# A new hand-tuned order for an attention pipeline: every stage's lag from a table, the first weights in quarters, and ScalarE scaling k while it rounds

## The chip, the cores and the metric

The kernel runs on one core of one Trainium2 chip. The metric is the device time of one execution in microseconds (us). A median over several executions is what a version is judged by; the profile comes from one execution of its own.

## What is computed

Three parts follow each other, all in float32:

```python
# attention: 2 batches x 8 heads, 768 rows, head size 64
mask   = bucket(q @ proj) == bucket(k @ proj)          # 6 sign bits
scores = where(mask, (q @ k.T) / 8, -1e9)
attn   = softmax(scores) @ v                            # -> x [1536, 512]
# experts: 4 experts, 512 -> 1024 -> 512
out    = sum_e p[:, e] * (relu(x @ w1[e]) @ w2[e])
# feed-forward: 512 -> 2048 -> 512, g a clamped square of h
y      = g(out @ w_in) @ w_out
```

## The kernel before

**Products in parts.** Each float32 operand is split into a rounded part ("high", type fp32r) and the remainder ("low"), and a product is made of two or three matmuls of such parts. TensorE (PE) makes the matmuls, ScalarE (ACT) rounds the high parts, VectorE (DVE) and GpSimd (POOL) subtract to get the low ones.

**Attention.** There are 16 heads h of 6 query tiles each, so 96 steps i. For each step `score` makes one tile of 128 x 768 scores in four matmuls (L492, L494; the second pair adds the mask, with `km_ops` holding its rows). `find_max` (DVE, L653), `exponentiate` (ACT, L786) and `normalise` (POOL, L893) follow. `turn` transposes four 128 x 128 blocks of the probabilities (L506); `high_turned` (ACT, L797) and `low_turned` (DVE, L662) split them. `attend` multiplies by v in three parts for each half head j (L519); `copy_lowpart` (ACT, L804) and `assemble` (DVE, L671) put the result together, and only then may the next half head's `attend` begin, as both use one bank of PSUM.

**Operands of a head.** SyncE (SP) loads k and q of head h into `kq_raw` (`load_qk`, L401, L402). `scale_k` multiplies the k half by 1/8 in place (POOL, L864; for head 1 DVE, L629). `high_qk` rounds to `kq_hi` (ACT, L777). `low_qk` subtracts, in two halves (POOL, L868; for head 1 DVE, L633). SP moves the parts to where the matmuls want them by DMAs from SBUF to SBUF: `move_high` (L408, L409) and `move_low` (L416 to L419). There is one `kq_raw`, so the load of the next head waits until `move_low` has landed. `project` (PE, L473) and `mask_bits` (DVE, L641) make the mask bits of the coming head in two halves, and `mask_rows` turns them into the rows of `km_ops` (POOL, L874; DVE, L647, for heads 0 and 1); the first score of a head waits for that.

**The order.** Nothing is scheduled by a tool. `attention_order()` gives each stage a time in units of one step, which is its head's or step's number plus a lag written by hand; the sorted list `ORDER` is walked by every engine's program, each taking the stages that are its own. So a lag fixes only which instruction stands before which on one engine. Engines meet by semaphores.

**After the attention.** PE goes through 24 units of weights of 1 MB each, 778.7 us of dense products (L447). Units 0 and 1 are loaded during the attention (`load_unit`) and split (`split_unit`, L754 on ACT, L850 on POOL). Parts of unit 0's first products are made in the tail of the attention (`early_hidden`, with `early_split`).

Of the kernel before, what the change touches and what calls it, by code (L numbers as in the profile page):

```python
# [5 lines left out]
F32 = mybir.dt.float32  # L6
# [10 lines left out]
def build(nc, qT, kT, v, proj, domain_probs, w1, w2, w_in, w_out, identity, flip, gate_dram, out):  # L17
# [30 lines left out]

    def attention_order():
# [5 lines left out]
        for i in range(STEPS):  # L55
            at(i, "score", i)
            at(i + 0.3, "find_max", i)
            at(i + 1.14, "exponentiate", i)
            at(i + (4.1, 3.66, 4.24)[i % HQ], "normalise", i)
        for i in range(0, STEPS, HQ):  # L60
            at(i + 3.2, "find_unmatched", i)
            at(i + 3.3, "add_epsilon", i)
            at(i + 3.62, "invert", i)
        for i in range(0, STEPS, 2):
            for n in range(3):
                u = i // 2 * 3 + n
                at(i + (6.05, 6.83, 7.3)[n], "turn", u)
                at(i + (6.9, 7.61, 7.88)[n], "high_turned", u)
                at(i + (7.13, 7.83, 8.13)[n], "low_turned", u)
        for j in range(2 * HEADS):  # L70
            t = HQ * j
            for part, lag in enumerate((10.79, 11.07, 12.19)):
                at(t + lag, "attend", j, part)
            at(t + 12.86, "copy_lowpart", j)
            at(t + 12.98, "assemble", j)
            if j // 2 % 2:
                at(t + 13.89, "high_x", j)
                at(t + 14.01, "low_x", j)
        for h in range(HEADS):
            t = KT * h  # L80
            if h > 0:
                then = 0.63 if h == 2 else 0
                at(t - 11.32, "load_qk", h)
                at(t - 10.62 + then, "scale_k", h)
                at(t - 9.04 + then, "high_qk", h)
                at(t - 8.54 + then, "move_high", h)
                at(t - 8.9 + then, "low_qk", h, 0)
                at(t - 8.67 + then, "low_qk", h, 1)
                at(t - 6.0 + then, "move_low", h)
            late = 0.8 if h == 1 else 0  # L90
            for half, (lag, then) in enumerate(((-3.66, -3.27), (-2.53, -1.56))):
                at(t + lag + late, "project", h, half)
                at(t + then + late, "mask_bits", h, half)
            at(t - 1.54 + late, "mask_rows", h)
# [879 lines left out]
```

## Time and profile before

| | |
|---|---|
| median of 3 runs | 1044.69 us (1043.06 to 1044.71) |
| the profiled execution, its own time | 1042.86 us |
| its span, first to last instruction | 1040.7 us |
| PE busy | 1018.7 us, 98% of the span |
| DVE, ACT, POOL busy | 473.0, 394.3, 462.5 us |

The span is some 2.2 us shorter than that execution's time, which has a start and an end outside the instructions. The profile counts a matmul as busy from its issue to the end of its passage, and neighbours overlap, so PE shows as busy even where it does not issue at its full rate; its waits are clearer in the rows of PEld, the weight loads. DVE, ACT and POOL are nearly idle over most of the span but full in the first 240 us.

### The profile page before, as it was taken

How to read it: one execution, taken by the hardware profiler on the slowest of the kernel's cores; microseconds unless marked ns; L12 is line 12 of the kernel's file. 1: busy time of each engine (PE TensorE's matmuls, PEld its weight loads, DVE VectorE, ACT ScalarE, POOL GpSimd, SP SyncE). 2: the span in 40 equal slices, each digit the busy share in tenths (PEclk: the TensorE clock that was granted, in tenths of full speed). 3: DMA queues.
4: the chain of work that ended last, by engine and by line, in shares of the span. 5: the costliest groups of instructions: out<-in, count | busy, mean ns of one | idle time of the engine just before them, and what ended most of it. 6: DMA issues, size and time to landing. Idle time of an engine off the chain costs nothing.

```text
span 1040.7 us, 13048 instructions
## 1 busy us (share of the span) xinstructions
PE 1018.7 (98%) x4976; PEld 869.7 (84%) x4976; DVE 473.0 (45%) x726; ACT 394.3 (38%) x758; POOL 462.5 (44%) x437
## 2 busy tenths in 40 slices
PE   5899999999999999999999999999999999999998
PEld 4799999998888888888888888888888888888887
DVE  6799999996222222222222222222375334253342
ACT  4799999996211203112031120311225124051240
POOL 2788888883010351532515326153016327063250
PEclk9999999999999999999999999999999999999999
DMA  5745445420510111011110111001110201101002
GB/s 136 209 128 130 115 121 130 123 61 2 202 41 1 40 41 40 1 41 41 41 34 8 41 40 41 24 17 41 41 41 1 81 1 41 40 1 41 1 21 101
DMA packets 28269, 59.94 MB, mean 58 GB/s; under 512 B 3888, under 2 KB 6576, under 8 KB 28080
## 3 DMA queue, kind: packets, MB, share of 16 engines
q1 hardware_dynamic: 27888, 58.72, 19.3%
q8 instruction: 40, 0.66, 0.3%
q10 hardware_dynamic: 320, 0.39, 0.1%
q14 instruction: 21, 0.17, 0.1%
HBM read 38.24 MB, written 3.17 MB: 40 GB/s over the span
## 4 chain that ended last, share of the span: by engine, by line
PE 86%; POOL 5%; issue 3%; DVE 3%; ACT 2%; DMA 1%; SPq 1%; POOLq 0%; ACTq 0%
PE psum L447 75%; PE psum L519 4%; PE psum L506 3%; POOL probs L893 2%; PE psum L492 2%; PE psum L494 1%; DVE probsT_lo L662 1%; PE psum L473 1%; ACT probs L786 1%; DVE row_negmax L653 1%; ACT probsT_hi L797 1%; DMA kq_raw<-in_qT 1%; POOL km_ops L874 1%; POOL kq_raw L868 1%; POOL kq_raw L864 1%
## 5 line engine op out<-in xcount | busy, mean ns | idle before, releaser
L447 PE MATMUL psum<-x_hi,w_hi 128*128 128x512 f32 (+1 forms) x592 | 227.0, 384 | 0.0
L447 PE MATMUL psum<-x_hi,w_lo 128*128 128x512 f32 (+1 forms) x592 | 226.9, 383 | 0.0
L447 PE MATMUL psum<-x_lo,w_hi 128*128 128x512 f32 (+1 forms) x592 | 226.9, 383 | 0.0
L850 POOL TENSOR_TENSOR w_lo<-w_raw,w_hi 128x512 fp32r<-128x512 f32 x96 | 123.2, 1290 | 221.7 <-ACT w_hi L754 221.7
L830 ACT ACTIVATE h_hi<-psum 128x512 fp32r<-128x512 f32 (+1 forms) x92 | 54.2, 589 | 390.6 <-PE psum L447 390.6
L447 PE MATMUL psum<-h_hi,w_hi 128*128 128x512 f32 x384 | 149.4, 389 | 0.0
L447 PE MATMUL psum<-h_lo,w_hi 128*128 128x512 f32 x384 | 149.4, 389 | 0.0
L447 PE MATMUL psum<-h_hi,w_lo 128*128 128x512 f32 x384 | 149.4, 389 | 0.0
L687 DVE SCALAR_TENSOR_TENSOR h_lo<-psum,h_hi 128x512 fp32r<-128x512 f32 (+1 forms) x92 | 62.6, 680 | 187.5 <-ACT h_hi L830 187.5
L915 POOL TENSOR_TENSOR acc<-acc,tmp 128x512 f32<-128x512 f32 x72 | 93.2, 1294 | 119.2 <-DVE tmp L707 119.2
L447 PEld LDWEIGHTS psum<-x_hi,w_lo 128*128 128x128 f32 x592 | 111.2, 188 | 21.9
L447 PEld LDWEIGHTS psum<-x_hi,w_hi 128*128 128x128 f32 x592 | 111.2, 188 | 21.8
L447 PEld LDWEIGHTS psum<-x_lo,w_hi 128*128 128x128 f32 x592 | 111.2, 188 | 21.7
L908 POOL TENSOR_TENSOR h_lo<-tmp,h_hi 128x512 fp32r<-128x512 f32 x48 | 62.2, 1295 | 138.5 <-ACT h_hi L837 138.5
L707 DVE TENSOR_TENSOR tmp<-psum,gate 128x512 f32<-128x512 f32 x84 | 58.0, 691 | 143.7 <-PE psum L447 143.7
L662 DVE TENSOR_TENSOR probsT_lo<-psum,probsT_hi 128x512 fp32r<-128x512 f32 x144 | 96.4, 688 | 14.3 <-ACT probsT_hi L797 12.3
L893 POOL TENSOR_SCALAR probs<-probs,row_weight,row_even 128x768 f32<-128x768 f32 x96 | 94.2, 985 | 8.7 <-DVE row_weight L658 3.0
L653 DVE TENSOR_REDUCE row_negmax<-psum 128x1 f32<-128x770 f32 x96 | 91.3, 951 | 5.4 <-PE psum L494 5.3
L786 ACT ACTIVATE probs<-psum,row_negmax 128x768 f32<-128x768 f32 x96 | 86.7, 903 | 10.3 <-DVE row_negmax L653 7.5
L506 PE MATMUL psum<-ident,probs 128*128 128x128 f32 x576 | 87.1, 274 | 2.3 <-DVE probsT_lo L662 1.5
L797 ACT ACTIVATE probsT_hi<-psum 128x512 fp32r<-128x512 f32 x144 | 84.2, 601 | 12.9 <-PE psum L506 8.1
L447 PEld LDWEIGHTS psum<-h_lo,w_hi 128*128 128x128 f32 x384 | 72.1, 188 | 15.0
(75 smaller groups left out, 1472.0 us busy)
## 6 DMA issues: line engine op xcount, KB each, us to landing
w_raw<-in_w SPq DMA_DIRECT2D x16, 1024.0 KB, 5.2
w_raw<-in_w_in SPq DMA_DIRECT2D x4, 1024.0 KB, 5.1
w_raw<-in_w_out SPq DMA_DIRECT2D x4, 1024.0 KB, 5.2
v_raw<-in_v SPq DMA_DIRECT2D x16, 192.0 KB, 3.2
gate<-gate_dram SPq DMA_DIRECT2D x1, 3072.0 KB, 9.7
out<-acc SPq DMA_DIRECT2D x12, 256.0 KB, 2.0
kq_raw<-in_kT SPq DMA_DIRECT2D x15, 192.0 KB, 3.1
kq_raw<-in_qT SPq DMA_DIRECT2D x15, 192.0 KB, 3.7
```

The costliest lines, as they stand in the source:

```text
L447: made = e.matmul(psum[:, bank, 0:width], left, right, start=t == 0 and n == 0, stop=t == MT - 1 and n == 2)
L506: made = e.transpose(ps[:, P * n:P * n + P], probs[:, i % PROBS, P * kt:P * kt + P], ident[:])
L653: e.tensor_reduce(row_negmax[:, i:i + 1], psum[:, bank:bank + 2, 0:HALF + 1], AXES.XY, ALU.max, negate=True).then_inc(negmax_done, 1)
L662: e.tensor_tensor(turned_view(u, probsT_lo), turn_psum(("turn", key)), turned_view(u, probsT_hi).bitcast(F32), ALU.subtract).then_inc(turn ...
L687: e.scalar_tensor_tensor(out=lo, in0=ps, scalar=0.0, in1=hi.bitcast(F32), op0=ALU.max, op1=ALU.subtract).then_inc(hidden_low, 1)
L707: e.tensor_tensor(t, ps, gate_view(c, b), ALU.mult).then_inc(gated, 1)
L786: e.activation(probs[:, i % PROBS, :].rearrange("p (a b) -> p a b", a=2), psum[:, bank:bank + 2, 0:HALF], ACT.Exp, bias=row_negmax[:, i:i ...
L797: e.activation(turned_view(u, probsT_hi), turn_psum(("turn", key)), ACT.Copy).then_inc(turned_high, 1)
L850: e.tensor_tensor(w_lo[:, u % 2, t, :], w_raw[:, u % 2, t, :], w_hi[:, u % 2, t, :].bitcast(F32), ALU.subtract).then_inc(w_low_done, 1)
L893: e.tensor_scalar(probs[:, i % PROBS, :], probs[:, i % PROBS, :], row_weight[:, i:i + 1], row_even[:, i:i + 1], ALU.mult, ALU.add).then_in ...
L908: e.tensor_tensor(h_lo[:, b, a, :], tmp[:, tmp_slot(g), :], h_hi[:, b, a, :].bitcast(F32), ALU.subtract).then_inc(g_low, 1)
L915: e.tensor_tensor(piece, piece, tmp[:, tmp_slot(g), :], ALU.add).then_inc(acc_added, 1)
```

## The change

1. The lags come from one table `LAGS`, with different values by parity of a head's half or by position, and so many stages change places. In the steady heads: the last third of `attend` of every even half head (A6_2 below) moves ahead of the next head's first score; the middle third stands directly behind the first in the odd ones; `copy_lowpart` and `assemble` go ahead of `add_epsilon` and `invert`; `high_qk` moves one exponentiation forward on ACT; on POOL both halves of `low_qk` stand together, behind `scale_k`, and the fifth `normalise` of a head stands ahead of `scale_k`. Splits of the first weights are placed at eight times of their own, most of them later. In the tail the first `early_hidden` stands ahead of a half head's `attend` and one `early_split` moves back.
2. Units 0 and 1 are loaded as four DMAs of 256 KB each, spread over `ORDER`, where they were one DMA of 1 MB.
3. `high_qk` scales while it rounds (the activation's scale is the column `kq_scale`) and waits for the load itself; `scale_k` on POOL comes after it and only prepares `low_qk`. For head 1 `scale_k` is gone: the low part is one instruction that scales and subtracts.
4. The projection's two identical pairs of small instructions (rounded part and remainder) become one pair.
5. The order of `mask_rows` against its neighbours on POOL is stated by waits that are worked out from `ORDER`.

```diff
-            at(i, "score", i)
-            at(i + 0.3, "find_max", i)
-            at(i + 1.14, "exponentiate", i)
-            at(i + (4.1, 3.66, 4.24)[i % HQ], "normalise", i)
+            for stage in ("score", "find_max", "exponentiate", "normalise"):
+                at(i + LAGS[stage][i % KT], stage, i)
...
+    LAGS = {'score': [0, 0, 0, 0, 0, 0], 'find_max': [0.3, 0.3, 0.27, 0.3, 0.3, 0.3],
+            'exponentiate': [0.95, 1.14, 1.14, 1.19, 1.14, 1.14],
+            'normalise': [3.89, 3.74, 3.99, 3.89, 2.89, 4.14], ...
+            'attend': [10.79, 11.12, 11.7, 10.79, 10.99, 12.19],
+            'copy_lowpart': [12.24, 12.64], 'assemble': [12.84, 12.84], ...
+            'load_qk': -10.68, 'scale_k': -10.99, 'high_qk': -10.12, 'low_qk': [-9.96, -9.78],
+            'move_high': -6.69, 'move_low': -5.77, ...
+            'first_units': [8.71, 10.83, 14.71, 16.71, 20.71, 22.71, 26.71, 28.71],
+            'split_unit': [17.67, 25.64, 37.02, 49.1, 59.81, 69.26, 77.07, 86.08]}
...
-            for part, lag in enumerate((10.79, 11.07, 12.19)):
-                at(t + lag, "attend", j, part)
-            at(t + 12.86, "copy_lowpart", j)
-            at(t + 12.98, "assemble", j)
...
-                at(t - 11.32, "load_qk", h)
-                at(t - 10.62 + then, "scale_k", h)
-                at(t - 9.04 + then, "high_qk", h)
...
-    EARLY = [(2.0, 7.0), ..., (3.0, 7.01), ...]
+    EARLY = [(1.78, 7.0), ..., (3.0, 8.15), ...]
...
 # sync
+                    u, t = key
+                    e.dma_start(w_raw[:, u, t, :], unit_source(u)[:, t, :]).then_inc(w_loaded[u], 16)
...
 # scalar, high_qk
+                    e.wait_ge(kq_loaded, 32 * h)
-                    e.activation(kq_hi[:], kq_raw[:], ACT.Copy).then_inc(kq_high_done, 1)
+                    e.activation(kq_hi[:], kq_raw[:], ACT.Copy, scale=kq_scale[:]).then_inc(kq_high_done, 1)
...
 # vector, low_qk of head 1
-                    e.tensor_tensor(kq_raw[:, cols], kq_raw[:, cols], kq_hi[:, cols].bitcast(F32), ALU.subtract)
+                    e.scalar_tensor_tensor(out=kq_raw[:, cols], in0=kq_raw[:, cols], scalar=kq_scale[:],
+                                           in1=kq_hi[:, cols].bitcast(F32), op0=ALU.mult, op1=ALU.subtract)
...
 # gpsimd
-                    e.wait_ge(kq_loaded, 32 * key[0])
+                    e.wait_ge(kq_high_done, key[0])
```

On the four engines a steady head (24 to 29) reads as follows; S is a score, T a turn, A5_2 the last third of half head 5's attend, H high_qk, W a weight split.

```
PE before:  S24 T27 A4_2 T28 S25 T29 A5_0 S26 T30 A5_1 proj T31 S27 A5_2 T32 proj S28 T33 A6_0 T34 S29 A6_1 T35 | S30 T36 A6_2
PE after:   S24 T27 T28 S25 T29 A5_0 A5_1 S26 proj T30 T31 S27 A5_2 T32 proj S28 T33 A6_0 T34 S29 A6_1 T35 A6_2 | S30 T36
ACT before: ... high28 high29 exp25 high30 H6 exp26 ...
ACT after:  ... high28 W high29 H6 exp25 high30 exp26 ...
POOL before: norm20 W norm21 scale6 norm22 low6_0 unmatched24 norm23 low6_1 norm24 mask_rows5 norm25
POOL after:  norm21 norm22 scale6 W low6_0 low6_1 norm23 unmatched24 norm24 mask_rows5 norm25
```

On DVE the only change in a steady head is that `assemble` goes ahead of `invert` once.

## Rows read from the trace of the kernel before

**Rows 1.** Windows: stretch, length, busy us of each engine, granted clock, DMA.
```profile
28.00:42.00 14.00, 10.91 (x59) 9.44 (x58) 9.50 (x14) 8.91 (x20) 10.45 (x12) 0.88 0.93 282
42.00:236.00 194.00, 192.15 (x1256) 181.97 (x1255) 182.45 (x287) 180.91 (x388) 167.76 (x194) 1.00 0.45 114
236.00:262.00 26.00, 24.56 (x162) 22.71 (x161) 15.82 (x28) 16.04 (x34) 9.09 (x10) 1.00 0.01 2
262.00:1040.70 778.70, 775.49 (x3450) 643.02 (x3448) 248.03 (x360) 174.75 (x293) 267.39 (x209) 1.00 0.11 38
```

**Rows 2.** Waits of PE's weight loads, 42 to 236 us: total, times, longest.
```profile
PEld psum L492 <- POOL km_ops L874: 2.1, 4, 0.7
PEld psum L506 <- POOL probs L893: 1.1, 3, 0.6
PEld psum L506 <- issue: 1.0, 3, 0.5
PEld psum L519 <- issue: 0.7, 3, 0.3
...
```

**Rows 3.** The same waits in the attention's tail, 236 to 262 us.
```profile
PEld psum L519 <- issue: 1.1, 1, 1.1
PEld psum L519 <- DVE probsT_lo L662: 0.8, 1, 0.8
```

**Rows 4.** Waits of ACT and POOL, 42 to 236 us.
```profile
ACT kq_hi L777 <- POOL kq_raw L864: 3.1, 5, 1.1
...
POOL kq_raw L864 <- DMA kq_raw<-in_qT: 7.8, 8, 1.7
POOL km_ops L874 <- DVE qm_ops L641: 7.8, 10, 2.5
```

**Rows 5.** A steady head's operands on the timeline of POOL and ACT: start, length.
```profile
153.13 1.01 POOL L868 TENSOR_TENSOR kq_raw<-kq_raw,kq_hi 128x384 f32<-128x384 f32 x1
...
161.60 0.92 ACT L786 ACTIVATE probs<-psum,row_negmax 128x768 f32<-128x768 f32 x1
...
162.99 0.90 POOL L864 TENSOR_SCALAR kq_raw<-kq_raw,kq_scale 128x768 f32<-128x768 f32 x1 [0.92 <-DMA kq_raw<-in_qT]
```

**Rows 6.** Head 1's scaling and rounding on the timelines of DVE and ACT.
```profile
9.01 0.62 DVE L629 TENSOR_SCALAR kq_raw<-kq_raw,kq_scale 128x768 f32<-128x768 f32 x1 [1.20 <-DMA kq_raw<-in_qT]
...
9.66 0.84 ACT L777 ACTIVATE kq_hi<-kq_raw 128x768 fp32r<-128x768 f32 x1 [1.57 <-DVE kq_raw L629]
```

**Rows 7.** Heads 2 and 3 at the start, timelines of ACT, POOL, SP and PE.
```profile
19.21 0.90 ACT L786 ACTIVATE probs<-psum,row_negmax 128x768 f32<-128x768 f32 x1 [1.45 <-DVE row_negmax L653]
...
20.42 0.91 POOL L864 TENSOR_SCALAR kq_raw<-kq_raw,kq_scale 128x768 f32<-128x768 f32 x1 [11.66 <-DMA kq_raw<-in_qT]
...
24.55 1.95 POOL L893 TENSOR_SCALAR probs<-probs,row_weight,row_even 128x768 f32<-128x768 f32 x2
...
28.77 0.60 SPq L402 DMA_DIRECT2D kq_raw<-in_qT  x1
29.41 0.59 SPq L379 DMA_DIRECT2D w_raw<-in_w  x1
...
32.85 0.90 POOL L864 TENSOR_SCALAR kq_raw<-kq_raw,kq_scale 128x768 f32<-128x768 f32 x1 [3.00 <-DMA kq_raw<-in_qT]
...
33.78 0.84 ACT L777 ACTIVATE kq_hi<-kq_raw 128x768 fp32r<-128x768 f32 x1 [3.14 <-POOL kq_raw L864]
34.53 0.88 ACT L786 ACTIVATE probs<-psum,row_negmax 128x768 f32<-128x768 f32 x1
...
35.56 0.62 PE L492 MATMUL psum<-k_ops,q_ops 128*128 128x384 f32 x2 [1.79 <-ACT probs L786]
```

**Rows 8.** The page's DMA issues: count, KB each, median us to landing.
```profile
kq_raw<-in_qT SPq DMA_DIRECT2D x15, 192.0 KB, 3.7
```

**Rows 9.** Groups by line, first 250 us: busy, mean ns, idle before.
```profile
L786 ACT ACTIVATE probs<-psum,row_negmax 128x768 f32<-128x768 f32 x96 | 86.7, 903 | 10.3 <-DVE row_negmax L653 7.5 <-PE psum L506 2.6
...
L777 ACT ACTIVATE kq_hi<-kq_raw 128x768 fp32r<-128x768 f32 x15 | 12.9, 859 | 8.8 <-POOL kq_raw L864 7.2 <-DVE kq_raw L629 1.6
```

More of the change, by code:

```diff
@@ L64, in attention_order @@
[L64 to L69, printed above, removed]
+            for stage in ("find_unmatched", "add_epsilon", "invert"):
+                at(i + LAGS[stage][i // HQ % 2], stage, i)
+        for u in range(STEPS * KT // TURN):
+            i = u * TURN / KT
+            for stage in ("turn", "high_turned", "low_turned"):
+                at(i + LAGS[stage][u % (KT * KT // TURN)], stage, u)
@@ L70, in attention_order @@
         for j in range(2 * HEADS):
             t = HQ * j
-            for part, lag in enumerate((10.79, 11.07, 12.19)):
-                at(t + lag, "attend", j, part)
-            at(t + 12.86, "copy_lowpart", j)
-            at(t + 12.98, "assemble", j)
+            for part in range(PARTS):
+                at(t + LAGS["attend"][PARTS * (j % 2) + part], "attend", j, part)
+            for stage in ("copy_lowpart", "assemble"):
+                at(t + LAGS[stage][j % 2], stage, j)
             if j // 2 % 2:
-                at(t + 13.89, "high_x", j)
-                at(t + 14.01, "low_x", j)
+                for stage in ("high_x", "low_x"):
+                    at(t + LAGS[stage][j % 2], stage, j)
@@ L89, in attention_order @@
[L89 to L94, printed above, removed]
-            at(t + 2.62, "load_v", h)
-            at(t + 5.0, "high_v", h)
-            at(t + 5.62, "low_v", h)
+                for n, stage in enumerate(("load_qk", "scale_k", "high_qk", "move_high", "move_low")):
+                    at(t + LAGS[stage] + later[n], stage, h)
@@ new lines, in attention_order @@
+                for half in range(2):
+                    at(t + LAGS["low_qk"][half] + later[5 + half], "low_qk", h, half)
+            for half in range(2):
+                at(t + LAGS["project"][half] + later[7 + half], "project", h, half)
+                at(t + LAGS["mask_bits"][half] + later[9 + half], "mask_bits", h, half)
+            at(t + LAGS["mask_rows"] + later[11], "mask_rows", h)
+            for stage in ("load_v", "high_v", "low_v"):
+                at(t + LAGS[stage], stage, h)
@@ L125, in build @@
     split_place = {k: n for n, k in enumerate(split_order)}
+    on_gpsimd = [(stage, key) for stage, key in ORDER
+                 if stage in ("normalise", "find_unmatched", "low_x", "low_v", "split_unit")
+                 or stage in ("scale_k", "low_qk", "mask_rows") and key[0] > 1]
+    before_mask_rows = {key[0]: on_gpsimd[n - 1] for n, (stage, key) in enumerate(on_gpsimd) if stage == "mask_rows"}
+    after_mask_rows = {on_gpsimd[n + 1]: key[0] for n, (stage, key) in enumerate(on_gpsimd) if stage == "mask_rows"}
+    assert not any(stage == "mask_rows" for stage, _ in before_mask_rows.values())
     EARLY_GROUPS = len(early)
@@ L632, in vector_program @@
                     e.wait_ge(kq_high_done, 1)
-                    e.tensor_tensor(kq_raw[:, cols], kq_raw[:, cols], kq_hi[:, cols].bitcast(F32), ALU.subtract).then_inc(early_low, 1)
+                    e.scalar_tensor_tensor(out=kq_raw[:, cols], in0=kq_raw[:, cols], scalar=kq_scale[:], in1=kq_hi[:, cols].bitcast(F32),
+                                           op0=ALU.mult, op1=ALU.subtract).then_inc(early_low, 1)
                 elif stage == "mask_bits":
```

72 lines of the change are left out of this document (38 added, 34 removed).

## The prediction

> **What bounds the kernel now.** I first cut the span into stages [rows 1]. The dense products after 262 us take 778.7 us with PE busy for 775.5 of them; the change touches nothing there (its units 2 to 23 are loaded and split as before), so at most the first 262 us can move. In these all four engines are full at once: between 42 and 236 us PE is busy 192.2 of 194 us, DVE 182.5, ACT 180.9, POOL 167.8. The 1256 matmuls there, some 92 to a head, give 194 / 1256 x 92 = 14.2 us a head.
>
> Which one ends last is read from waits. PE's weight loads waited 2.1 + 1.1 + 1.0 + 0.7 = 4.9 us in those 194 us [rows 2]; the other engines waited longer (POOL 7.8 us for a load and 7.8 us for mask bits, ACT 3.1 us for POOL's scaling [rows 4]) without PE standing still for all of it. PE issues almost without pause, so in steady heads no order of stages can give back more than about these 5 us. The tail adds 1.1 + 0.8 = 1.9 us [rows 3]. The start is the poorest stage: in 28 to 42 us PE is busy 10.9 of 14 us, and the granted clock is 0.88 on average [rows 1], so TensorE was at the lower of its two levels (1.2 GHz) for 0.24 of that stretch, 3.4 us, at a cost of half of it, 1.7 us. The first score behind head 3's rounding had waited 1.79 us there [rows 7].
>
> **The start, step by step.** Head 1: the scaling on DVE (9.01, 0.62 us) goes, and ACT rounds at once instead of at 9.66 [rows 6], so everything behind it in the chain of operands is 0.6 us earlier. The combined scale and subtract takes the place of a subtract of the same 384 columns; I put nothing for it. The first score gains nothing: DVE now does both low parts ahead of both mask bits, back to back, and ends at the same time. The one pair of small projection instructions in place of two saves some 0.3 us on DVE ahead of the first projection, but the second half's projection waits for other work; nothing on the path.
>
> Head 2: its load lands 0.6 us earlier, at 19.8 instead of 20.4 [rows 7]. ACT now takes head 2's rounding ahead of the third exponentiation, which ran at 19.21. So that one waits until 19.8 + 0.85 = 20.65, a loss of 1.4 us there; the next ones come near their old times again, because ACT has the rounding behind it. POOL: scaling until 21.55, two low parts of 1.01 us [rows 5] until 23.6, where before they ended at 24.55 (the start of the first normalise [rows 7]). That is 0.95 us earlier for normalise, for the first turns and for the operands' moves.
>
> Head 3: the load issued at 28.77 goes out at 27.8. It landed just before 32.85, 4.05 us after its issue, with a weight load of 1 MB issued 0.64 us behind it [rows 7]; its median is 3.7 us [rows 8], and two quarters (512 KB) now stand behind it in place of 2 MB. I take 3.7: landed at 31.5. Rounding starts there and not at 33.78, since POOL's 0.90 us of scaling no longer lies ahead. But it is also one exponentiation earlier on ACT, so the order is rounding to 32.35, an exponentiation of 0.9 us, a half of a turn at 0.5 us, and then the exponentiation that ran at 34.53: it starts at 33.75, 0.8 us earlier. The score of 35.56 and all of PE behind it gain that: **0.8 us**. Bounds: if the load still takes 4.05 us, 0.45; if the lower clock does not come back behind a shorter idle stretch, 1.7 more; if PE, which now waits in one piece of some 2.5 us ahead of the late exponentiation, drops to the lower clock once more than before, 1.7 less.
>
> **The steady heads.** The 2.1 us on `km_ops` [rows 2] are the first score of a head waiting for mask bits and then for POOL's one instruction on them. Now the last third of an even half head's attend stands between the second projection and that score: four matmuls, 0.7 us, as long as the longest of the four waits (0.7). The same third is then missing behind the score, where nothing waited for it. I count all 2.1 as gone. POOL also comes to its place earlier: it waited for loads 7.8 us in 13 heads, 0.6 us each [rows 4], and this wait moves to ACT. Half of the 1.1 us that transposes waited for normalise goes, 0.5. Of the 0.7 us in which attend waited for `assemble`, those of odd half heads go, as copy and assemble now have 1.1 us more: 0.4. The 1.0 us of "issue" stays. Sum 3.0 us. PE running closer to its rate meets DVE sooner, which is busy 94% of the stretch [rows 1]; I put 0.5 us for such new waits: **2.5 us**. Bounds: 0 (DVE or ACT takes over) and 4.9.
>
> Does rounding that early make ACT wait? In the head of [rows 5] the load landed at 162.9, and the exponentiation that the rounding now precedes ran at 161.60, so with the load where it was ACT would stand 1.3 us in every head. The load moves, however, since it hangs on the head before: from the end of the second low part, 154.14, to the next landing are 8.8 us; then rounding 0.85, scaling 0.90, two low parts 2.02 and some 0.2 between them. This loop takes 12.8 us, 1.4 less than a head's 14.2, so the load settles ahead of ACT's turn. I put nothing, and the case that it does not is a rival.
>
> The rounding itself gets a scale from a column where it had a constant. Nearest rows: 859 ns for it, and 903 ns for the exponentiation, which has such a column and reads as many elements [rows 9]: 0 to 0.04 us each, at most 0.7 us over 15 heads, on an engine that is not the bound; nothing. The Trainium skill (ScalarE: Activation LUTs, What ACT_TABLE_LOAD costs) says that each operand of this kind adds about 93 ns, which would be 1.4 us over 15 heads, and 1.4 us off the gain if ACT were the bound. The difference of those two rows, 44 ns, is half of that.
>
> Six more DMA issues of 0.6 us stand on SP's queue, in gaps between a load and the next head's first move; each split now finds its unit complete or waits for four landings, and the first split is 3 steps (7 us) later than before. Nothing.
>
> **The tail.** The 1.1 us wait ahead of an odd half head's attend [rows 3] is now filled: the first `early_hidden`, whose inputs are ready when the last exponentiation is done, stands ahead of it, and the assembly that was waited for goes on meanwhile: **1.1 us**, with 0 and 1.9 as bounds. The 0.8 us in front of the even half head before it stays, since its order is unchanged. The weight splits that moved back lie beside free time of ACT and POOL.
>
> **Sum.** 0.8 + 2.5 + 1.1 = 4.4 us. Against the profiled execution, 1042.9 - 4.4 = 1038.5 (span 1036.3). The median of the runs shown is 1.8 us above that execution, so 1044.7 - 4.4 = 1040.3 us.
>
> **The rivals.**
> A. ACT waits for the load in every head, and it ends **slower**. For it: the landing at 162.9 against 161.60, and a margin of only 1.4 us in the loop, which the v load and the quarters share. It decides from a loop longer than a head: 2.2 us more on its DMAs would make it 15.0, and 0.8 us a head over 13 heads less the start's and tail's 1.9 is +8.5, near 1053; half as much gives 1048. Against it: the same DMAs in the stretch took the median or so.
> B. **Little moves.** DVE (busy 182.5 of 194 us, with short waits between) is as near to its limit as PE, and PE's waits only change their name. Then steady heads give 0.5 instead of 2.5, or the start gives nothing: 1042.5 to 1043.
> C. **The clock.** The stretch at the lower level is gone: 4.4 + 1.7 = 6.1, 1038.6. For it: before, PE stood still several times around it, once for 1.79 us [rows 7], and that wait shrinks. Against it: the earlier wait for head 3's load gets longer in one piece. Its opposite, a second stretch at 1.2 GHz, costs 1.7 and gives 1042. The Trainium skill (TensorE: Matmul & The Clock Gate, What's actually happening) calls the lower level the default, from which activity releases; the 0.88 behind PE's waits agrees with it, and by the page alone a wait in one piece speaks for the second stretch.
> D. The quarters do not help head 3: included in the 0.45 of the start.
>
> **Chances.** Forecast 0.47, C 0.15, its opposite 0.10, B 0.18, A 0.10. The measurement tells about 0.2% (2.1 us) from no change, so faster is below 1042.6 and slower above 1046.8. Faster takes all of C, 0.45 of the forecast's 0.47, 0.06 of the opposite and 0.06 of B: 0.72. Slower takes 0.08 of A and 0.02 of the rest: 0.10. Same: 0.18. The range for 8 in 10 leaves out most of A above and the full bounds below (4.9 and 1.9 with C): 1036.5 to 1044.5. The forecast's own range is 1038.5 to 1042.
>
> **What would show it.** In the profile after: no more wait of `kq_hi` on POOL, and `kq_hi` waiting for the DMA at most in heads 2 and 3; the score near 35.6 at about 34.8; waits of L492's weight loads on `km_ops` from 2.1 to near 0 us; no 1.1 us gap ahead of an attend near 242 us; the dense part as long as before, starting 4 to 5 us earlier. I would be wrong if `kq_hi` waits for its load in steady heads, if DVE's waits vanish while PE's grow, or if the granted clock shows two low stretches.

## The result, and the profile after

The changed kernel took **1034.1 us** (median of 4 runs, 1033.5 to 1035.6) against 1043.9 us (1042.6 to 1044.7) for the kernel before: a ratio of 0.9909, interval 0.9892 to 0.9927. The forecast was 1040.3 us with a range of 1036.5 to 1044.5. The sign was right; the size was not: 9.8 us instead of 4.4. The forecast stood on a median of 1044.7 us for the kernel before, so 0.8 of the 6.2 us between 1040.3 and 1034.1 lie in that base. The profiled execution took 1035.56 us, its span is 1033.9.

The windows of the kernel after, same columns as [rows 1]:

```profile
28.00:42.00 14.00, 12.34 (x71) 11.46 (x70) 10.94 (x16) 10.51 (x23) 10.27 (x14) 0.88 0.72 194
42.00:236.00 194.00, 192.59 (x1280) 187.09 (x1278) 185.94 (x292) 185.02 (x399) 170.00 (x196) 1.00 0.45 119
236.00:262.00 26.00, 26.00 (x160) 23.65 (x159) 11.82 (x21) 11.58 (x25) 7.37 (x8) 1.00 0.12 47
```

In the same 194 us PE now makes 1280 matmuls where it made 1256, and DVE and ACT are 3.5 and 4.1 us busier. The waits of PE's weight loads, 42 to 236 us, then those of 236 to 262 us, beside [rows 2, 3]:

```profile
PEld psum L526 <- DVE probsT_lo L666: 0.9, 1, 0.9
PEld psum L499 <- ACT probs L790: 0.8, 1, 0.8
PEld psum L513 <- issue: 0.5, 1, 0.5
PEld psum L499 <- POOL km_ops L896: 0.2, 1, 0.2
PEld psum L526 <- issue: 0.2, 1, 0.2
```

```profile
PEld psum L526 <- issue: 0.2, 1, 0.2
```

The 2.1 us on `km_ops` are 0.2, the 1.1 us gap near 242 us is gone, and the 0.8 us on `probsT_lo` are still there (0.9; earlier now, so the row falls into the stretch ahead). The waits of ACT and POOL that answer to [rows 4]:

```profile
ACT kq_hi L781 <- DMA kq_raw<-in_qT: 1.2, 1, 1.2
...
POOL km_ops L896 <- DVE qm_ops L645: 7.3, 9, 2.5
...
POOL kq_raw L887 <- ACT kq_hi L781: 2.5, 5, 1.5
```

ACT waited for one load in all steady heads. POOL still waits for DVE's mask bits as it did. Heads 2 and 3 at the start, timelines of ACT, SP and PE (start, length), beside [rows 7]:

```profile
19.05 0.93 ACT L781 ACTIVATE kq_hi<-kq_raw,kq_scale 128x768 fp32r<-128x768 f32 x1 [1.29 <-DMA kq_raw<-in_qT]
...
27.54 0.60 SPq L408 DMA_DIRECT2D kq_raw<-in_qT  x1
...
30.88 0.93 ACT L781 ACTIVATE kq_hi<-kq_raw,kq_scale 128x768 fp32r<-128x768 f32 x1 [1.45 <-DMA kq_raw<-in_qT]
31.72 0.88 ACT L790 ACTIVATE probs<-psum,row_negmax 128x768 f32<-128x768 f32 x1
...
33.07 0.90 ACT L790 ACTIVATE probs<-psum,row_negmax 128x768 f32<-128x768 f32 x1
...
35.22 0.84 PE L499 MATMUL psum<-k_ops,q_ops 128*128 128x384 f32 x2
```

Head 3's load goes out 1.2 us earlier than the 28.77 of before and lands in 3.3 us; the exponentiation that ran at 34.53 runs at 33.07. The score of 35.56 runs at 35.22, slowly (0.84 us for two matmuls that took 0.62): the granted clock shows a second stretch of 3.4 us at 1.2 GHz here.

To see where the time went I cut each trace at the same instructions: the first score (S0), the first score of head 3 (S18), that of head 15 (S90), the last attend, the end. "low" counts the stretches of 3.4 us at 1.2 GHz ahead of the dense part. All but "low" are read from the starts of the matmuls, in us.

| kernel | S0 to S18 | S18 to S90 (a head) | S90 to last attend | to the end | low |
|---|---|---|---|---|---|
| before | 43.1 | 171.7 (14.31) | 32.4 | 780.7 | 1 |
| after | 42.1 | 167.6 (13.97) | 30.6 | 780.9 | 2 |
| after, run again | 41.0 | 166.5 (13.88) | 30.6 | 780.9 | 1 |

So the start gave 1.0 to 2.1 us (0.8 forecast), the steady heads 4.1 to 5.2 (2.5), the tail 1.8 (1.1).

### The profile page after: what moved, and what is told of

It reads as the page before. It is cut to its first block, busy times and chain, and to the rows that moved or that the text cites. A ratio compares the mean times of both kernels' runs of the same rounds, so it can differ in the third digit from the quotient of the medians.

```text
span 1033.9 us, 13051 instructions
## 1 busy us (share of the span) xinstructions
PE 1015.0 (98%) x4976; PEld 872.5 (84%) x4976; DVE 471.4 (46%) x723; ACT 394.1 (38%) x758; POOL 462.7 (45%) x437
## 4 chain that ended last, share of the span: by engine, by line
PE 92%; DMA 2%; POOL 1%; DVE 1%; ACT 1%; issue 1%; SPq 1%; ACTq 0%; POOLq 0%
PE psum L454 76%; PE psum L526 5%; PE psum L513 5%; PE psum L499 2%; PE psum L501 2%; PE psum L480 1%; DMA kq_raw<-in_qT 1%; DMA k_ops<-kq_raw 1%; ACT probs L790 1%; DVE probsT_lo L666 1%; POOL probs L913 1%; DVE row_negmax L657 1%; POOL kq_raw L891 0%; ACT probsT_hi L801 0%; ACT kq_hi L781 0%
## 5 line engine op out<-in xcount | busy, mean ns | idle before, releaser
L454 PEld LDWEIGHTS psum<-h_hi,w_lo 128*128 128x128 f32 x384 | 72.1, 188 | 15.0
```

The lines of the kernel that those rows point to most:

```text
L454: made = e.matmul(psum[:, bank, 0:width], left, right, start=t == 0 and n == 0, stop=t == MT - 1 and n == 2)
```

## The experiments

Each kernel is compared with the kernel before on its own chip. Ratios in the table have 95% intervals of 0.0009 to 0.0016 to either side (`whole_units` and `lags_alone` 0.0021), and 0.001 is about 1 us. A group of old lags in the new table gives the old order only where its neighbours kept their lags; where a run puts a stage at a place that neither kernel has, that is said.

| kernel | median, us | ratio | a steady head | what waited, PE's weight loads, 42 to 236 us |
|---|---|---|---|---|
| after, run again | 1034.9 | 0.9912 | 13.88 | 1.1 us in all |
| `chain_alone` | 1041.7 | 0.9979 | 14.27 | 2.4 `km_ops`, 2.4 `probs` |
| `attend_only` | 1038.6 | 0.9951 | 14.06 | none on `km_ops` |
| `third_moved` | 1037.0 | 0.9940 | 13.95 | none on `km_ops` |
| `copy_only` | 1044.5 | 1.0002 | 14.43 | 2.2 `km_ops`, 2.5 attend on issue |
| `third_back` | 1034.6 | 0.9911 | 13.95 | 0.6 `km_ops` |
| `third_mask` | 1035.9 | 0.9920 | 14.07 | 0.8 `km_ops`, once |
| `copy_behind` | 1034.8 | 0.9918 | 13.95 | 0.8 attend on `probsT_lo`, 0.5 `probs` |
| `copy_far` | 1041.0 | 0.9981 | 14.40 | 7.4 attend on issue |
| `third_copy` | 1042.1 | 0.9985 | 14.49 | 7.5 attend on issue |
| `attend_old` | 1047.9 | 1.0043 | 14.77 | 11.6 attend on issue |
| `operands_old` | 1042.0 | 0.9982 | 14.43 | 7.0 turns on issue |
| `turns_old` | 1051.3 | 1.0075 | 15.06 | 15.4 turns on POOL's `probs` |
| `lags_alone` | 1061.9 | 1.0180 | 15.83 | 24.1 score on ACT's `probs` |
| `tail_old` | 1035.7 | 0.9920 | 13.98 | 0.9 attend on `probsT_lo`, 0.8 `probs` (the late load) |
| `whole_units` | 1038.4 | 0.9947 | 13.87 | 2.6 `probs`, once |
| `start_a` | 1034.1 | 0.9908 | 13.96 | 0.9 attend on `probsT_lo`, 0.8 `probs` (the late load) |
| `start_b` | 1035.4 | 0.9919 | 13.88 | 0.9 attend on `probsT_lo` |

**The same kernel again, and one late load.** 

> The changed kernel unchanged, a second time, as the base for the others. If the profiled execution of the changed kernel (1035.6 us) had a chance loss of 1.3 us where one head's load came late, this one shows none or another and its span is near 1032. If that loss belongs to the order, it comes again at the same head, near 171 us.

Measured 1034.9 us (1033.4 to 1035.1); the profiled execution was 2.2 us shorter than the first. Half of that is one head, which took 15.19 us in the first and 13.98 in the second, where all twelve took 13.75 to 13.98. Its operands in the first trace: SP's timeline, the landing times of the moves issued in 161 to 164 us (last column), and ACT.

```profile
163.53 0.60 SPq L425 DMA_DIRECT2D km_ops<-kq_hi  x1
167.06 0.49 SPq L407 DMA_DIRECT2D kq_raw<-in_kT  x1
```

```profile
k_ops<-kq_raw SPq DMA_DIRECT2D x1, 192.0 KB, 4.8
```

```profile
171.04 0.94 ACT L781 ACTIVATE kq_hi<-kq_raw,kq_scale 128x768 fp32r<-128x768 f32 x1 [1.18 <-DMA kq_raw<-in_qT]
```

And in the second:

```profile
162.58 0.60 SPq L425 DMA_DIRECT2D km_ops<-kq_hi  x1
164.43 0.49 SPq L407 DMA_DIRECT2D kq_raw<-in_kT  x1
```

```profile
k_ops<-kq_raw SPq DMA_DIRECT2D x1, 192.0 KB, 3.1
```

One `move_low` took 4.8 us instead of 3.1, so the next load could only be issued 3.5 us behind the last move instead of 1.85, and ACT, whose rounding has been moved forward, stood 1.2 us. The traces of `start_a`, `tail_old` and `third_mask` show the same at the same head; `third_back`, `copy_behind` and `start_b` don't. It is rival A in miniature: ACT stands 1.0 to 1.3 us, once.

The trace shows what is different at a late move. A 16 KB packet that the profile calls "instruction" runs beside it; the queues of the first trace in 163 to 165 us:

```profile
q8 instruction: 1, 0.02, 3.4%
```

It starts 1.86 us behind the issue of the late move; in the second trace the packet comes 2.6 us behind, when the move has all but landed. Over all 20 traces this kind of move (`k_ops<-kq_raw`) was issued 220 times in 55 to 225 us. 15 took more than 3.4 us, and all 15 had such a packet starting between 0.25 us ahead of their issue and 2.0 us behind it; none of the other 205 had one there. No run moves the packet, so this is read from the traces alone. A late move costs only where ACT has no slack: the second trace has one too, of 4.9 us at 91.3 us, and ACT waited 0.01 us there.

**The change in two halves.** `chain_alone` keeps the old order and the whole units, and takes the new scaling and the one projection pair:

```diff
+ # scalar: e.activation(kq_hi, kq_raw, Copy, scale=kq_scale)
+ LAGS: all old, but 'scale_k': -8.95        # behind high_qk, ahead of low_qk
```

> The kernel before with part 3 and 4 alone (ScalarE scales while it rounds, one pair of projection instructions); GpSimd's scaling stands directly ahead of the low parts, all else in the old order. Theory 1: 1042 to 1043.5, a gain of the 0.8 us at the start and little more. Theory 2: 1036 to 1038.

`lags_alone` is the reverse: the new order with POOL (DVE for head 1) scaling first, and whole units. 

> The new table of lags, but the weights as whole units and k scaled by GpSimd ahead of ScalarE's rounding (by VectorE for head 1), as before. Theory 1 (the order is what gives the gain: PE's waits at a head's first score and ahead of attend go away by what stands between them): 1036 to 1038, 6 to 8 of the 9.8 us. Theory 2 (the gain is the shorter way from load to rounding, by which ScalarE and GpSimd stop waiting): 1041 to 1044, as rounding stands earlier on ScalarE and now waits for GpSimd's scaling in every head.

The chain alone, with whole units, is worth 0.2% (1 to 3 us by its interval). Its trace shows a gain and a loss at the start. The first score of head 2 (S12) comes 26.5 us behind S0 instead of 29.2, but from there to S18 are 17.9 us instead of 13.8, as ACT stood for head 4's load:

```profile
48.40 0.94 ACT L781 ACTIVATE kq_hi<-kq_raw,kq_scale 128x768 fp32r<-128x768 f32 x1 [2.55 <-DMA kq_raw<-in_qT]
```

`attend_only`, `copy_only` and `third_moved` show the same (26.5 to 27.0 us, then 16.6 to 18.8, ACT standing 2.9 to 3.6); the kernel before does not. What this load waited for is told at the quarters. Chain and quarters in the old order were not run together. The lags alone, also with whole units, cost 18 us: ACT's early rounding now waits for POOL's scaling. One of PE's two largest waits in the first, and its largest in the second:

```profile
PEld psum L499 <- POOL km_ops L896: 2.4, 7, 0.5
```

```profile
PEld psum L500 <- ACT probs L794: 24.1, 12, 4.6
```

So this order cannot be had without the chain.

**The third of attend, undone from the new side.** My main step for the steady heads was that the even half head's last third, ahead of the next head's first score, covers the wait on `km_ops`.

```diff
-'attend': [10.79, 11.12, 11.7, 10.79, 10.99, 12.19]
+'attend': [10.79, 11.12, 12.19, 10.79, 10.99, 12.19]     # third_back
```

> The changed kernel with one thing undone, on TensorE's queue alone: the last third of an even half head's attend stands behind the next head's first score again (the lag 12.19 in place of 11.70), while copy_lowpart and assemble keep their new, earlier places. If it is the 0.7 us that this third puts between the second projection and the first score, PE's waits for km_ops come back, 0 to 0.3 us a head: 1036 to 1038. If it is the way from attend over copy and assemble to the next attend, the third is 0.35 us (four score matmuls' half) to 0.7 us later for it, every head loses that at its next attend: 1038 to 1042.

Little was lost: 1034.6 us, 13.95 a head instead of 13.88, with one wait of 0.6 us on `km_ops`, and a tail 0.8 us longer; the median shows neither. (The third stands directly behind the score; in the kernel before one turn stood between.) And `third_mask`, which also takes back the lags of the masks (`'mask_bits': [-3.27, -1.56], 'mask_rows': -1.54`, and `project`):

> The changed kernel with the even half head's last third back behind the score (as in third_back) and the old lags of mask_bits, mask_rows and project, which puts mask_rows behind invert on DVE again. Theory 3 (the wait on km_ops is closed twice in the changed kernel, by PE's order and by DVE's earlier masks, so that third_back alone showed nothing): the waits of the score's weight loads on km_ops come back, 1 to 2.4 us over the steady heads, a head takes 14.0 to 14.15 us, the median is 1036 to 1038. Theory 4 (the place of the third is worth nothing once the operands come early, whatever the masks do): as third_back, 13.9 a head and a median of 1034 to 1035.

13.80 to 13.96 us in every head but the one with the late load (16.06). This run does not decide between theories 3 and 4: those lags change no place in any steady head on any engine, only one on DVE for head 1 at the start, and the masks of a steady head stand in one order on DVE before and after the change. It is `third_back` a second time. Both together say that in the new order the third's place is worth about 1 us at most in the steady heads.

**The same third from the old side.** `third_moved` is `chain_alone` with the new lags of `attend`, `copy_lowpart` and `assemble`; `attend_only` has those of `attend` alone, `copy_only` those of the other two.

> The other way round: the old order with ScalarE scaling while it rounds (the kernel that took 1041.7) and only the new lags of attend, copy_lowpart and assemble. If these alone carry the steady heads to PE's own rate (13.87 us a head), it comes to 1036 to 1037 with the tail's wait left. If the places of rounding, scaling and normalise are needed too, it stays at 1039 to 1041.

> The chain_alone kernel (old order, ACT scales k while it rounds) with one more thing: the new lags of attend alone. Only PE's queue differs: in even half heads the last third of attend stands ahead of the next head's first score, and an odd half head's middle third stands one place earlier. Theory 1 (the third ahead of the score covers the wait on km_ops): the waits of the score's weight loads on POOL's km_ops, 2.4 us in 7 waits of chain_alone, go to near 0, a steady head falls from 14.27 to 13.95 us as in third_moved, the median is near 1037. Theory 2 (ACT's copy of the low part, which frees PE's psum and lets DVE assemble early, brings it): a head stays at 14.2 to 14.3, the median near 1041.5.

> The chain_alone kernel with the new lags of copy_lowpart and assemble alone; by the order of the queues only ACT's differs, with the copy one place earlier in even half heads, ahead of add_epsilon. Theory 1: nothing, 14.2 to 14.3 us a head and a median near 1041.5; somewhat slower if ACT waits there for an attend that PE has not yet done. Theory 2: 13.95 us a head and near 1037.

Here the step does what the prediction said: from `chain_alone` to `attend_only` the 2.4 us on `km_ops` vanish, a head falls by 0.21 us (2.5 us over 12) and the ratio by 0.0028 (2.9 us). The copy is worth another 1.1 us on top of it, and costs 2.4 us without it: ACT then reaches the copy before PE has made the third (eight waits of attend, 2.5 us). ACT's longest wait in `copy_only`, then the waits of `attend_only`'s weight loads, which have no row for `km_ops`:

```profile
ACT attn_lowpart L808 <- PE psum L526: 8.1, 14, 1.1
```

```profile
PEld psum L499 <- ACT probs L790: 2.2, 1, 2.2
PEld psum L513 <- issue: 1.9, 3, 0.9
PEld psum L526 <- issue: 1.2, 5, 0.3
...
```

So the wait on `km_ops` is closed by the third in the old order and by something else in the new. The traces show what: POOL comes in time. Head 8 in the kernel before, where DVE's mask bits were ready at 126.49, and in `third_back`, where they were at 122.18:

```profile
126.35 0.98 POOL L893 TENSOR_SCALAR probs<-probs,row_weight,row_even 128x768 f32<-128x768 f32 x1
127.50 0.83 POOL L874 TENSOR_SCALAR km_ops<-qm_ops 12x768 fp32r<-12x768 f32 x1 [0.16 <-POOL probs L893]
```

```profile
122.27 0.83 POOL L896 TENSOR_SCALAR km_ops<-qm_ops 12x768 fp32r<-12x768 f32 x1 [0.65 <-DVE qm_ops L645]
```

In the kernel before POOL ended `mask_rows` 1.3 to 1.8 us behind the mask bits in heads 4, 8 and 13 and 0.9 us behind in the others (the fourth wait, in head 5, came with mask bits 0.5 us late); in `third_back` 0.9 to 1.05 in all heads but 12, where the one wait is. Which of POOL's moved stages (normalise, low parts, splits) does it was not separated.

**ACT's copy.** `copy_behind` puts the copy behind `add_epsilon` and assemble behind `invert` (`'copy_lowpart': [12.45, 12.64], 'invert': [3.67, 3.8]`); `copy_far` puts it one place further, behind the next `high_turned` (`[12.86, 12.64]`); `third_copy` is `copy_far` with the third back as well; `attend_old` has all old lags of attend, copy and assemble.

> The changed kernel with only ScalarE's copy_lowpart behind add_epsilon again in every even half head and VectorE's assemble behind invert. TensorE's queue is the changed one. Theory 1b (the way from an attend's end over copy and assemble to the next attend sets the steady heads): TensorE waits for assemble again, 0.2 to 0.4 us a head, S18 to S90 169 to 171 us, time 1036.5 to 1039. Rival (what counts is how far TensorE runs ahead of the others, and copy and assemble have slack in the new order): within 0.7 us of 1034.8.

> The changed kernel with ACT's copy of the low part two places later in even half heads, behind add_epsilon and the next high_turned; the third of attend stays ahead of the score. third_copy had this place of the copy together with the third behind the score, and lost 7.5 us of waits on issue in front of attends. Theory 5 (the late copy alone holds PE's next attend, since it frees the psum that PE wants): the same waits, 14.4 us a head, a median near 1042. Theory 6 (an interaction: with the third ahead of the score, attend is finished 0.7 us earlier and so is the copy, so that a copy at this place is still in time): 13.9 to 14.05 us a head and 1034 to 1036.

> The changed kernel with the third back behind the score and ACT's copy of the low part back behind high_turned in even half heads: both pieces whose single undoing changed nothing are undone at once. If either of them can stand in for the other (an interaction), PE waits appear, 14.1 to 14.3 us a head and a median of 1037 to 1039, with waits of an attend on the copy (issue) or on assemble. If neither is worth anything beside the new operands' lags, 13.9 a head and 1034 to 1035.

> The changed kernel with the old lags of attend, copy_lowpart and assemble. If the third of attend that moved ahead of the next head's first score is what removed PE's wait for the mask rows, that wait comes back (some 2 us over 42 to 236 us) and the time is 2 to 3 us above the changed kernel, 1036 to 1037. If GpSimd's and ScalarE's earlier places did it, it stays within 1 us of 1034.

`copy_behind` has the places of the kernel before: there too the copy stood behind `add_epsilon` and ahead of `high_turned`. The place behind `high_turned` is in neither kernel. The old lag of 12.86 falls there only because `high_turned` has a new lag, and in `attend_old` this holds in both half heads; `attend_old` also has the third ahead of a turn, as `third_back` has.

The old place is free, so in the new order the copy's move brings nothing that these runs resolve. One place further costs 6.2 us (1041.0 against 1034.8 on the same chip), and 1042.1 us came with the third back as well, on another. `third_copy` was meant to undo the pieces of `third_back` and `copy_behind` together, but its copy stands a place later than `copy_behind`'s, so whether those two interact is not tested; `copy_far` shows that the copy's place is the cause. The chain on ACT, DVE, PEld and PE of `copy_far`:

```profile
100.48 0.60 ACT L801 ACTIVATE probsT_hi<-psum 128x512 fp32r<-128x512 f32 x1
101.10 0.49 ACT L808 ACTIVATE attn_lowpart<-psum 64x384 f32<-64x384 f32 x1
...
101.62 0.55 DVE L675 TENSOR_TENSOR attn_raw<-psum,attn_lowpart 64x384 f32<-64x384 f32 x1 [0.58 <-ACT attn_lowpart L808]
...
102.28 0.19 PEld L526 LDWEIGHTS psum<-probsT_hi,v_ops 128*128 128x128 f32 x1 [0.50 <-issue]
102.32 0.41 PE L526 MATMUL psum<-probsT_hi,v_ops 128*128 128x384 f32 x1 [0.29 <-DVE attn_raw L675]
```

A half of a turn (0.60 us) stands ahead of the copy, DVE stands 0.58 us at `assemble`, and the next attend, which uses the same bank, waits for it. A head costs 14.4.

**Operands and turns.** `operands_old` has the old lags of load, rounding, low parts and moves (`scale_k` at -8.95); `turns_old` those of `normalise`, `find_unmatched`, `turn` and `high_turned`.

> The changed kernel with the old lags of load, rounding, low parts and moves (rounding again one exponentiation later on ScalarE, GpSimd's scaling directly ahead of the low parts). If the shorter chain pays through these places, 1036 to 1040 and waits on GpSimd's normalise come back. If only the chain's length counts and not its places, 1034 to 1035; head 3 at the start would even gain, as an exponentiation of 0.9 us no longer waits behind its rounding.

> The changed kernel with the old lags of normalise, find_unmatched, turn and high_turned, the last group of lags that no run has undone by itself: POOL normalises one place later in some thirds, ACT's high_turned stands behind the next head's rounding. If the group is worth the 0.5 us that the forecast gave to normalise, the median is 1034.5 to 1035.5 and a head takes 13.9 us. If it is needed for the rest (as the copy is for attend), transposes wait for probs and a head takes 14.1 us or more, the median 1037 or more.

They cost 7 and 17 us, more than the whole change brought in the steady heads. `operands_old` puts rounding, scaling and low parts back nearly to `chain_alone`'s places. `turns_old` is not the old order: `scale_k`, which now waits for ACT's rounding, falls ahead of a head's fourth and fifth `normalise`; before it stood between the two and waited for the load, after it stands behind both. Their first waits, and POOL's in `turns_old`:

```profile
PEld psum L513 <- issue: 7.0, 12, 1.2
```

```profile
PEld psum L513 <- POOL probs L913: 15.4, 20, 2.4
```

```profile
POOL kq_raw L887 <- ACT kq_hi L781: 17.4, 11, 2.2
```

**The tail and the quarters.** `tail_old` has the old `EARLY`; `whole_units` loads units 0 and 1 as one DMA of 1 MB each, at the old places.

> The changed kernel with the old places of the early hidden products and their splits. The prediction gave the tail 1.1 us; the two traces say 1.7. So 1035.5 to 1036.5, with a wait of 1.1 us ahead of an attend near 235 us. If the tail's gain came from the earlier copy and assemble, nothing changes: 1034 to 1034.9.

The tail took 31.4 us instead of 30.6, so 0.8 us of the 1.8 are the reordered `EARLY`. The rest came with the lags of attend, as `attend_only` and `third_moved` (31.5 and 31.6 with the old `EARLY`) show 0.8 to 0.9 less than `chain_alone`'s 32.4, and `third_back`, with the new `EARLY`, has a tail 0.8 longer than the kernel after.

> The changed kernel with the first two weight units as one DMA of 1 MB each, issued where they were before, behind head 3's load. If the quarters matter, head 3's load lands 0.4 to 1 us later and ScalarE, whose rounding stands earlier now, waits for it: 1035.3 to 1037, with a single slow move or load more on the way. If not, 1034 to 1035.

1038.4 us, 3.7 us slower than the kernel after, run again, by the ratios (with both intervals, 1 to 6 us). Its six executions spread from 1034.4 to 1040.8, so not each of them loses it. In the profiled one it lies at the start: S0 to S18 took 46.6 us, and the last head of these, from its first score to head 3's, 18.0 instead of 13.8, with three low stretches of the clock ahead of the dense part. A steady head takes 13.87 as before. Head 3's moves issued in 30 to 38 us, landing time last, and then ACT at head 4:

```profile
k_ops<-kq_hi SPq DMA_DIRECT2D x1, 192.0 KB, 10.8
q_ops<-kq_raw SPq DMA_DIRECT2D x1, 192.0 KB, 6.6
k_ops<-kq_raw SPq DMA_DIRECT2D x1, 192.0 KB, 8.8
```

```profile
48.45 0.94 ACT L781 ACTIVATE kq_hi<-kq_raw,kq_scale 128x768 fp32r<-128x768 f32 x1 [2.98 <-DMA kq_raw<-in_qT]
```

The kernel after, same rows:

```profile
k_ops<-kq_hi SPq DMA_DIRECT2D x1, 192.0 KB, 3.1
q_ops<-kq_raw SPq DMA_DIRECT2D x1, 192.0 KB, 2.7
k_ops<-kq_raw SPq DMA_DIRECT2D x1, 192.0 KB, 3.1
```

Behind 2 MB of weights a move takes 6.6 to 10.8 us instead of 3, the next load goes out at 44.48 instead of 38.56, and ACT stands 3 us. The kernel before had whole units too, but its moves went out 2.3 us later, as the unshortened chain was later; `chain_alone` rounds at that kernel's place on ACT and still waits. Its moves issued in 30 to 38 us, and those of the kernel before:

```profile
k_ops<-kq_hi SPq DMA_DIRECT2D x1, 192.0 KB, 10.5
```

```profile
k_ops<-kq_hi SPq DMA_DIRECT2D x1, 192.0 KB, 5.5
```

So the shorter chain, not the early rounding on ACT, brings the moves into the weight loads, and the quarters take them out again. The Trainium skill (DMA: Bandwidth & Descriptors, Queues, rings and completion order) says that each DMA engine takes the descriptors of a ring in order. The landings of `whole_units` agree so far: the moves issued at 32.1 and 32.6 us landed at 39.7 and 43.4, the second unit, issued ahead of them at 29.5, at 41.7. Its rule to batch DMAs to 1 MiB or more (same page, Bandwidth) is for throughput; here 192 KB transfers were waiting behind, and the measurement decides for the quarters.

**A later rounding at the start.** Since ACT stands 1.29 and 1.45 us for the loads of heads 2 and 3, `start_a` rounds head 3 one exponentiation later, and `start_b` head 2 as well.

```diff
+later = {..., 3: LAGS["fourth_head"]}      # fourth_head: +0.9 for high_qk
```

> The changed kernel with head 3's rounding one exponentiation later on ScalarE. In the changed kernel's trace the rounding waits for its load until 30.9 us and exponentiation 7 runs only behind it at 31.7, while TensorE's score 9 waits until 32.75. With exponentiation 7 ahead of it, at 29.4, it is done before the load lands, so the rounding loses nothing and score 9 goes at about 30.7: PE reaches the first steady head 1 to 2 us earlier and may lose one stretch at 1.2 GHz: 1032.5 to 1034. If the start's end is set by the operands (rounding, moves) and not by the exponentiation, 1034 to 1035.

> start_a and the same for head 2: exponentiation 2 ahead of its rounding. The rounding would be 0.75 us later (19.8 in place of 19.05) and with it low parts, moves and head 3's load, while score 4 goes 1 us earlier. If the operands' chain sets the start, this is 0.5 to 0.8 us slower than start_a; if TensorE's idle time does, 0.5 us faster.

1034.1 us (1033.0 to 1034.2) and 1035.4. `start_a` is as fast as the kernel after or faster by up to 0.8 us, which these runs don't resolve. No version here is clearly faster than the kernel after.

## Why the prediction was wrong, step by step

**What bounds the kernel: the stages right, the ceiling just passed.** The dense part took 780.9 us against 780.7, so all came from the first 262. The ceiling of about 5 us for the steady heads was nearly right as well (it left out a wait of 0.4 us on ACT's `probs`): the run again gained 5.2 there. Its trace shows what is left, windows and waits of 42 to 236 us:

```profile
42.00:236.00 194.00, 193.30 (x1284) 187.77 (x1283) 186.07 (x294) 186.40 (x400) 171.92 (x198) 1.00 0.45 119
```

```profile
PEld psum L526 <- DVE probsT_lo L666: 0.9, 1, 0.9
PEld psum L526 <- issue: 0.2, 1, 0.2
```

**The steady term, 2.5 us: mis-sized, and this is the step that failed.** It measured 4.1 us in the profiled execution and 5.2 in the other. The prediction took 3.0 of the 4.9 us of waits and then took 0.5 off because "PE running closer to its rate meets DVE sooner". That did not come: with DVE busy 186 of 194 us, PE's waits are 1.1 us. PE reached its own rate: 92 matmuls at 194 / 1284 us each are 13.9 us a head, the 28 matmuls more are 4.2 us, and the waits of [rows 2] with 0.4 us on ACT's `probs` were 5.3 and are 1.1, the same 4.2 us. Between S18 and S90 alone the waits went from 5.3 to 0.2, 5.1 of the 5.2 us. So the term should have been the whole of the waits, the 4.9 that the prediction named as its upper bound and left out of its range. Of its parts:
- 2.1 for `km_ops`: the wait went (0.2), and `attend_only` shows the third doing it in the old order, 2.5 us. But `third_back` shows that in the new order it was not the third: POOL came in time without it.
- 0.4 for copy and assemble: 1.1 us on top of the third (from the ratios, which resolve about 1 us), so too small there; but in the new order `copy_behind` takes copy and assemble back and loses nothing.
- 0.5 for half the waits on normalise, nothing for the 1.0 of issue: both went as a whole; 0 and one wait of 0.5 us are left. In the undisturbed run neither is left.

What put me wrong was to price each edit against the old trace as if the others were not there. The third brings 2.9 us to the old order and its undoing costs the new one 0 to 1 by the ratios; the copy costs the old order 2.4 (`copy_only`), brings 1.1 on top of the third, and its undoing costs nothing. Such prices don't add. The operands' lags, taken back, cost 7.3 us by the ratios against the kernel after, run again. The 13.7 us of `attend_old` and the 17.0 of `turns_old` are prices of places that neither kernel has, so they show how narrow the new order is and not what the old places were worth.

**The start, 0.8 us: mechanism right, size low.** Every instant came as worked out to within 0.8 us: head 2's load at 19.0 (19.8 was said), issue at 27.5 (27.8), landing at 30.9 (31.5), the exponentiation at 33.07 (33.75). The score at 35.22 instead of 34.8 came in a second stretch at 1.2 GHz (34.2 to 37.6 us), the opposite of rival C, whose chance was 0.10, and one of the prediction's own signs of being wrong. It came behind a wait of PE in one piece, of 1.66 us, which the prediction had put at some 2.5. The run again waited 1.14 us at the same place and `tail_old`, whose first heads have the same order, 1.52, and neither has a second stretch. The Trainium skill (TensorE: Matmul & The Clock Gate, What's actually happening) has activity release the lower level; the trace agrees in that this stretch follows a wait, and these three waits do not tell which execution gets one. The start of the run again was 1.1 us shorter. That this is the price of a stretch, in place of 1.7, is not shown: `third_mask` was at 1.2 GHz for 6.8 us there and has the shortest start of that order (40.3 us). Rival B's prices were also added up too small: with 0.5 for the steady heads the sum is 2.4 and gives 1042.3, without the start 3.6 and 1041.1, where 1042.5 to 1043 was said.

**The quarters, "nothing": wrong.** They are worth 3.7 us in the new order, by a median over executions of which some lose nothing. The prediction looked only at head 3's load, and the bound of 0.45 was for that; what is behind the 1 MB transfers are head 3's moves and through them head 4's load. In the kernel before, head 4 lived with it: its load went out at 42.6 us, POOL waited 1.1 us, and S12 to S18 took 13.8 us. With the shorter chain it went out at 44.4 (`chain_alone`) and 44.5 (`whole_units`) and that stretch took 17.9 and 18.0. So the quarters avoid a loss that the shorter chain brings with whole units in either order, and a chain with quarters could keep the 2.7 us that `chain_alone` had won by S12 (an estimate from these traces).

**The rounding's price, 0 to 0.04 us: wrong, without effect.** Groups by line, 0 to 250 us, beside [rows 9]:

```profile
L790 ACT ACTIVATE probs<-psum,row_negmax 128x768 f32<-128x768 f32 x96 | 86.5, 901 | 7.7 <-DVE row_negmax L657 6.8 <-PE psum L513 0.6
...
L781 ACT ACTIVATE kq_hi<-kq_raw,kq_scale 128x768 fp32r<-128x768 f32 x15 | 14.2, 948 | 4.7 <-DMA kq_raw<-in_qT 4.7
```

948 ns against 859: 89 ns for the column. The Trainium skill (ScalarE: Activation LUTs, What ACT_TABLE_LOAD costs) says about 93, and it was right where my difference of two unlike rows (one reads PSUM, one SBUF) said 44. ACT was not the bound, so 1.3 us over 15 heads did not reach PE.

**The tail, 1.1 us: right for its edit, short as a sum.** The gap of 1.1 us is gone; `tail_old` gives back 0.8 of it. The tail gained 1.8, since the lags reach into it.

**Rival A** came once in 13 heads in some executions and not in others, with ACT standing 1.0 to 1.3 us; the loop of operands is short enough, as said. **Basis.** The profiled executions differ by 7.3 us, the medians by 9.8: before's lay 1.0 us below its median here, after's 1.5 above. Over all chips the executions of the kernel before, all but one, ran from 1041.6 to 1048.1 us, so part of any count made against one of them is chance.

**What stays open.** Which of POOL's moved stages lets `mask_rows` come in time when the third is back; what chain and quarters give in the old order; whether a move is late because of the instruction packet or only beside it; what one low stretch costs. Splits at eight new places and `low_x`, `high_x` were not undone by themselves.

## What to carry to other kernels

When an order is rewritten as a whole, ask first what PE would take if it never waited (here 13.9 us a head from its own matmul count), and give the case that the new order reaches it a chance of its own; a sum over edits priced in the old trace understates it. An edit must be tested from both sides, added to the old and taken from the new: the third was worth 2.9 us one way and 0 to 1 the other. And an old lag put back among new ones need not be the old place: print the order of each engine before the run, or two runs turn out to be one (`third_mask`, `third_back`), and a cost belongs to a place that no kernel had. And what a large transfer delays is not the load beside it but the next small move in the same queue that a loop hangs on.

## What the runs showed of the hardware

- A 192 KB move between parts of SBUF mostly lands in 2.7 to 3.1 us when it is one of the first two of its group (the two issued behind these in 3.1 to 5.1), and in 6.6 to 10.8 us behind two loads of 1 MB on the same queue.
- 15 of 220 moves of k's low part took 3.5 to 5.1 us instead of 3.1, each with a 16 KB packet of the profile's "instruction" kind starting between 0.25 us ahead of its issue and 2.0 us behind it; no other had one there.
- A scale from a column costs ACT 89 ns on 128 x 768, SBUF to SBUF (948 against 859 ns).
- The time at 1.2 GHz ahead of the dense part varied from none (`third_moved`, `copy_only`) to 20.5 us (`lags_alone`: two stretches of 3.4 and two of 6.8), and from 3.4 to 6.8 us between two executions of the same kernel.
